# Two sets of score banks, the second unit's steps moved, gates later, and one more buffer for turned weights and three for output

**Profiler page.** One profiled execution on the slowest core, in us unless ns is written; L12 is line 12 of the kernel. 1 busy time (PEld: TensorE's weight loads), 2 busy tenths in 40 slices (PEclk: granted clock), 3 DMA queues, 4 the chain that ended last, 5 costly groups with the idle time before them and its releaser, 6 DMA issues.

```text
span 1298.6 us, 19454 instructions
## 1 busy us (share of the span) xinstructions
PE 1240.6 (96%) x7136; PEld 1025.6 (79%) x7136; DVE 685.4 (53%) x1750; ACT 384.0 (30%) x858; POOL 224.9 (17%) x252
## 2 busy tenths in 40 slices
PE   8989999999999999999999999999688899999988
PEld 8878888888888888888888888888576777787766
DVE  5785474464564563563563233113766666656641
ACT  4452131131132122212212111112434444444445
POOL 3441000000000000000000000014634534543221
PEclk9999999999999999999999999999889999999989
DMA  8731721711712612702701402503457576676632
GB/s 191 182 97 43 145 39 35 148 29 38 148 27 50 139 26 73 126 13 73 132 7 37 98 1 65 114 1 86 124 161 198 153 210 199 179 186 175 187 90 73
DMA packets 344736, 133.05 MB, mean 102 GB/s; under 512 B 240960, under 2 KB 329024, under 8 KB 344640
## 3 DMA queue, kind: packets, MB, share of 16 engines
q1 hardware_dynamic: 296400, 108.85, 34.8%
q10 hardware_dynamic: 48240, 22.94, 7.1%
HBM read 72.10 MB, written 42.86 MB: 89 GB/s over the span
## 4 chain that ended last, share of the span: by engine, by line
PE 81%; DVE 9%; DMA 4%; SPq 3%; ACT 2%; issue 2%; ACTq 0%; DVEq 0%
PE hb L1421 30%; PE yb L1509 29%; PE sc L1421 11%; PE ob L1663 4%; PE pa L1438 3%; PE sc L1629 2%; SPq L662 1%; DVE prob L1363 1%; PE pa L1429 1%; DMA pt<-turned 1%; DVE px L1345 1%; DMA turned<-px 1%; DMA out_dram<-osb 1%; SPq L518 1%; DVE gate L1307 1%
## 5 line engine op out<-in xcount | busy, mean ns | idle before, releaser
L1212 DVE SCALAR_TENSOR_TENSOR hid_lo<-hb,hid_hi 128x512 fp32r<-128x512 f32 x144 | 99.5, 691 | 383.3 <-ACT hid_hi L858 383.3
L858 ACT ACTIVATE hid_hi<-hb 128x512 fp32r<-128x512 f32 x144 | 85.9, 597 | 614.7 <-PE hb L1421 614.7
L1509 PE MATMUL yb<-hid_hi,w_hi 128*128 128x512 f32 x576 | 226.5, 393 | 2.4 <-DVE hid_lo L1212 2.4
L1421 PE MATMUL hb<-xn_hi,w_hi 128*128 128x512 f32 (+1 forms) x580 | 228.1, 393 | 0.0
L1421 PE MATMUL hb<-xn_lo,w_hi 128*128 128x512 f32 (+1 forms) x580 | 225.1, 388 | 0.0
L1421 PE MATMUL hb<-xn_hi,w_lo 128*128 128x512 f32 (+1 forms) x580 | 225.0, 388 | 0.0
L1509 PE MATMUL yb<-hid_hi,w_lo 128*128 128x512 f32 x576 | 224.3, 389 | 0.0
L1509 PE MATMUL yb<-hid_lo,w_hi 128*128 128x512 f32 x576 | 224.1, 389 | 0.0
L1421 PEld LDWEIGHTS hb<-xn_hi,w_hi 128*128 128x128 f32 x580 | 108.9, 188 | 25.6 <-issue 2.2
L1509 PEld LDWEIGHTS yb<-hid_hi,w_hi 128*128 128x128 f32 x576 | 108.1, 188 | 25.0 <-issue 2.8
L985 ACT ACTIVATE prob<-prob,nmax 128x128 f32<-128x128 f32 (+3 forms) x144 | 84.7, 588 | 142.9 <-DVE nmax L1363 131.4
(11 more groups left out here) (207 smaller groups left out, 1882.0 us busy)
## 6 DMA issues: line engine op xcount, KB each, us to landing
qx<-in_q_dram SPq DMA_DIRECT2D x32, 288.0 KB, 5.5
ksb<-in_k_dram SPq DMA_DIRECT2D x8, 1024.0 KB, 5.7
vsb<-in_v_dram SPq DMA_DIRECT2D x32, 256.0 KB, 4.7
stage<-in_moe_w_ch_dram SPq DMA_DIRECT2D x16, 512.0 KB, 4.0
xn_lo<-ksb SPq DMA_DIRECT2D x128, 64.0 KB, 2.0
y_scratch<-ysb SPq DMA_DIRECT2D x32, 256.0 KB, 2.8
ysb<-xsb SPq DMA_DIRECT2D x128, 64.0 KB, 2.1
out_dram<-osb SPq DMA_DIRECT2D x32, 256.0 KB, 2.8
```

What stands on the lines that cost most here:

```text
L858: act.activation(HID[f % 2][0][:], hb[f % 2][:], ACT.Relu).then_inc(sems["hhi_a"], 1)
L1212: dve.scalar_tensor_tensor(out=lo[:], in0=hb[f % 2][:], scalar=0.0, in1=plain(hi[:]), op0=ALU.max, op1=ALU.subtract).then_inc(sems["hlo_v" ...
L1421: ins = pe.matmul(dst, l, r, start=(n == 0), stop=(n == len(terms) - 1))
L1509: ins = pe.matmul(yb[j][:], l, r, start=(f == 0 and m == 0 and not first), stop=(f == FT - 1 and m == 2), skip_group_check=True)
```

**Timings so far.**

| | us |
|---|---|
| median of 3 runs (1300.19 to 1300.74) | 1300.72 |
| the profiled execution, its own time | 1300.94 |
| its span, first to last instruction | 1298.6 |
| TensorE busy (96% of the span) | 1240.6 |
| VectorE busy (53%) | 685.4 |
| ScalarE busy (30%) | 384.0 |
| GpSimd busy (17%) | 224.9 |

**Reference program.**

```python
# 1. linear attention, 8 heads of 64
q_s = exp(q - max(q, -1)); q_s /= sum(q_s, -1) + 1e-9
k_s = exp(k - max(k, 2));  k_s /= sum(k_s, 2) + 1e-9
x = einsum(q_s, einsum(k_s, v))                    # tokens x 512
# 2. normalised MLP, 512 -> 2048 -> 512
x = x + relu(norm(x) * g @ w_ch1) @ w_ch2
# 3. four attention experts of head size 64, two of them kept for a token
logits = x @ w_gate; topk = the 2 largest; w = softmax(logits[topk])
for e in range(4):
    q, k, v = x @ wq[e], x @ wk[e], x @ wv[e]
    scores = where(causal, -1e9, 0.125 * q @ k.T)
    a = exp(scores - max(scores)); a /= sum(a) + 1e-9
    out += w[e] * (a @ v @ wo[e])                  # where e is in topk
```

**Patch.**

1. Scores take `SC[:, 0:2]` and `TB` by turns, pair by pair. A pair's scores wait only for the minima of the pair before the last one. In the last batch, where `TB` is needed, all stays.
2. On VectorE the minimum, and on ScalarE the exponential, of a second unit (odd s) come first in their step, ahead of the evacuation of the last step's fill. Those of a first unit stay where they were.
3. The gates stand at steps 14, 15 and 17, with the exponential between parts two and three at step 15.
4. Four buffers `PX` instead of three; five buffers `osb` instead of two. SyncE's step for the write is one earlier, and comes behind the store in a step. The output weights are split at step 13, behind the same scaling as before.

```diff
@@ buffers
-        PX = [sb(f"px{n}", [P, 2 * CW], F32, st2) for n in range(3)]
+        PX = [sb(f"px{n}", [P, 2 * CW], F32, st2) for n in range(4)]
-        osb = [sb(f"osb{n}", [P, D], F32, st2) for n in range(2)]
+        osb = [sb(f"osb{n}", [P, D], F32, st2) for n in range(NT)]
+        GATES_AT = (14, 15, 17)
@@ banks of the scores
+        def second(n, turn):
+            return unit(n, turn)[1] % 2 == 1
+        TB2 = TB[:].rearrange("p (a c) -> p a c", a=2)
+        def score_banks(n, turn):
+            k = [k for k, us in enumerate(TWOS) if n in us][0]
+            return SC[:, 0:2, :] if turn or k % 2 == 0 else TB2
@@ SyncE, batch
                 for n in range(UNITS):
-                    for k, shift in twos_at(n, 5, first, last):
-                        if not (last and shift == 0):
-                            write_turned(st, shift, k)
                     f = fill_at(n - 1, first, last)
                     if f and f[0][0] == "OUT":
                         out_store(st, -1, f[0][1])
+                    for k, shift in twos_at(n, 4, first, last):
+                        if not (last and shift == 0):
+                            write_turned(st, shift, k)
@@ GpSimd, scale and batch
-                    if nth >= 3:
-                        pool.wait_ge(px_out[nth % 3], 64 * (nth // 3))
+                    if nth >= 4:
+                        pool.wait_ge(px_out[nth % 4], 64 * (nth // 4))
-                    if first and n == 14:
+                    if first and n == 13:
@@ ScalarE, output
-                per = (3, 2)[i % 2] * 16
-                act.wait_ge(o_out[i % 2], st[0] * (2 * per) + ((st[1] + shift) * per + (i // 2 + 1) * 16))
-                act.copy(osb[i % 2][0 : ROWS[t], :], src[0 : ROWS[t], :]).then_inc(sems["osb_a"], 1)
+                if st[1] + shift:
+                    act.wait_ge(o_out[i], 16 * (st[1] + shift))
+                act.copy(osb[i][0 : ROWS[t], :], src[0 : ROWS[t], :]).then_inc(sems["osb_a"], 1)
@@ ScalarE, batch
                 for n in range(STEPS_LAST if last else UNITS):
+                    if n < UNITS and second(n, last):
+                        exponentials(st, n, last)
...
-                    if n < UNITS:
+                    if n < UNITS and not second(n, last):
+                        exponentials(st, n, last)
-                    if n == 11 and not last:
+                    if n == GATES_AT[1] and not last:
                         gate_exp(st, 1)
@@ VectorE, batch
                 for n in range(STEPS_LAST if last else UNITS):
+                    if n < UNITS and second(n, last):
+                        masked(st, n, first, last)
...
-                    if n < UNITS:
+                    if n < UNITS and not second(n, last):
                         masked(st, n, first, last)
...
-                    if not last and n in (10, 11, 13):
-                        gates(st, 1, (10, 11, 13).index(n))
+                    if not last and n in GATES_AT:
+                        gates(st, 1, GATES_AT.index(n))
@@ TensorE, scores
-                if n:
-                    need2(pe, "nmax_v", st, 0, n)
+                free = n if last else n - 2 + (n % NS == 0)
+                if free > 0:
+                    need2(pe, "nmax_v", st, 0, free)
                 elif not first:
-                    need2(pe, "nmax_v", st, -1, UNITS)
+                    need2(pe, "nmax_v", st, -1, UNITS + free)
```

More of the change, by code:

```diff
@@ L687, in _ @@
                 out_store((0, 7), 0, i, OUT_LAST)
-            sp_.wait_ge(o_out[0], 16 * (3 * B + 1))
-            sp_.wait_ge(o_out[1], 16 * (2 * B + 1))
+            for o in o_out:
+                sp_.wait_ge(o, 16 * B)
         @block.gpsimd
@@ L1613, in scores @@
                     need2(pe, "qklo_v", st, 0, 4 * p + 4)
-                if n:
-                    need2(pe, "nmax_v", st, 0, n)
+                free = n if last else n - 2 + (n % NS == 0)
+                if free > 0:
+                    need2(pe, "nmax_v", st, 0, free)
                 elif not first:
-                    need2(pe, "nmax_v", st, -1, UNITS)
+                    need2(pe, "nmax_v", st, -1, UNITS + free)
                 w = keys_of(s)
+                x = score_banks(n, last)
                 if s == NS - 1:
                     for half in range(2):
-                        ins = products(SC[:, half, 0 : S // 2], three([x[:, p, :] for x in QT], [x[:, p, half * S // 2 : (half + 1) * S // 2] for x in K]))
+                        ins = products(x[:, half, 0 : S // 2], three([x[:, p, :] for x in QT], [x[:, p, half * S // 2 : (half + 1) * S // 2] for x in K]))
                     ins.then_inc(sems["s_mm"], 1)
@@ L1628, in scores @@
                             r = slice(e * HD, (e + 1) * HD)
-                            ins = pe.matmul(SC[:, e, 0:w], Q[a][r, p, s // 2 * P : (s // 2 + 1) * P], K[b][r, p, 0:w], start=(m == 0), stop=(m == 2))
+                            ins = pe.matmul(x[:, e, 0:w], Q[a][r, p, s // 2 * P : (s // 2 + 1) * P], K[b][r, p, 0:w], start=(m == 0), stop=(m == 2))
                             if m == 2:
```

34 lines of the change are left out of this document (17 added, 17 removed).

**After the run.** New time over old: 0.9849, so faster.

The changed kernel takes 1280.11 us, the median of four runs (1276.76 to 1284.22), against 1300.45 for four runs of the kernel before beside it: a ratio of 0.9849, 95% interval 0.9815 to 0.9883, so 20 us less. Forecast were 1272 with a range of 1257 to 1287. The sign is right and the time lies in the range; 8 of the forecast 29 us are missing. The profiled execution is the slowest of the four, 1284.22 us with a span of 1282.4.

What follows compares the result with a forecast made beforehand. TensorE was held up by waits in the engines' order of work, no engine being full in the second phase. Gains of 15.5 (batches 1 to 5), 2, 9 and 2.7 sum to 29.2 us, giving 1272; range 1257 to 1287.

Steps and rivals of the forecast that it cites:

- Second unit first: Batches 1 to 5: delaying evacuations costs nothing (0.3 to 0.8 if cover fails); steps 4 and 8 give back 0.2 us.
- rival 3: The change only moves the wait: ScalarE frees banks too late and half the gain stays away, 1286 us; chance 0.14.
- Gates at 14, 15, 17: Batches 1 to 5: gates clear of GpSimd's splits; with the banks this removes step 13's wait, 2.3 us a batch.
- Five output buffers: Steps 13 to 17, batches 1 to 5: ScalarE's 1.23 us store wait and bank waits go, 1.4 us a batch.
- What is late next: Step 17's sum waits for unit 8's block, 8.4 us after turning: 0.8 us charged a batch, bounds 0 and 2.
- The loads of y: Issued behind block 7's write they cost nothing; sharing engines with block 8 stays inside the bound of 0.2 us.
- Batch 0: Ends at about 947.8 instead of 956.88, unit 8 being turned sooner: gain of 9 us, bounds 5 and 11.
- Last batch: Unit 7's exponential goes ahead of a waiting copy, so the next pair's 2.55 us wait goes: gain 2.7, bounds 0 and 5.
- The two rules: Trainium skill pages on GpSimd port locks and DMA time, judged against rows: scalings do not block; round trips take 8.4 us, not 5.
- rival 2: Moved gates are held by GpSimd scalings at steps 15 and 17, 1.5 us a batch given back, 1281 us; chance 0.08.
- rival 1: Block chains do not bind; transfers return 1 to 2 us sooner, nearly 5 us a batch gained, 1258 us; chance 0.13.
- Rival 4: Slower: y's loads fall on block 8 and each of two round trips a batch grows by 3 us, 1308; chance 0.05.

Runs made afterwards that it cites:

- experiment 1: Kernel before with only the gates moved to steps 14, 15, 17: 1289.1 us, ratio 0.9918.
- (2): Kernel before with only the second set of score banks, scores taking them by turns: 1298.67 us, ratio 1.0001.
- (3): Changed kernel with the gates back at steps 10, 11, 13: 1302.42 us, ratio 1.0019.
- (5): Changed kernel with two output buffers, three for turned blocks and SyncE's old order: 1288.42 us, ratio 0.9904.
- Experiment 6: Changed kernel with the second unit's minimum and exponential back behind the evacuations of their step: 1283.2 us, ratio 0.9856.
- (9): Changed kernel with the blocks of units 8 and 17 turned, written and loaded one step sooner: 1263.94 us, ratio 0.9734.
- experiment 10: Changed kernel with the four loads of y spread over steps 8, 10, 12 and 14 of the batch before: 1288.39 us, ratio 0.9919.

**Why the prediction was right, and where it was not.**

**Two sets of score banks.** Right that the minima of steps 4, 8 and 13 stop being waited for. Wrong where it said that with the banks the gates' move takes the 2.3 us of step 13: the gates alone take it (experiment 1), and the banks alone move it to the output banks (2).

**Second unit first, "I cost it at nothing".** Right for batches 1 to 6, where no evacuation is waited for once the gates are moved. Missed: the bank wait of 1.88 us in batch 0, and that this part turns slow gates into slow evacuations (3). That is rival 3; with the gates moved it does not occur.

**Gates at 14, 15, 17.** Right: the operations slow before take 0.13 to 0.24 us each in batches 1 to 5. They met no scaling of GpSimd there either, and that was partly luck of place: with the same steps, experiment 1 has them beside scalings in several batches. The walk through VectorE put the turning of unit 8 at 1035.3, 31.3 us into the batch, and the mean of batches 1 to 5 is 31.3. It missed the small operation of 1.32 us that stands beside a split now, at no harm to this sum.

**Five output buffers, 1.4 us.** Right as a mechanism. Taken from the full change, together with the fourth buffer for turned blocks and SyncE's order, they cost 8 us (5), about 1.4 in each of six batches; how much is theirs alone no run shows.

**What is late next, 0.8 us.** This is the step that failed in size. It took the 8.4 us of unit 17's trip for unit 8's. The trips of unit 8 in the trace of before had taken 9.1 on the average, and take 9.1 in that of after. That it travels among the stores of output and unit 17 does not is the likely reason; it is argued, and no run takes the stores away. So the block lands at 40.4 and not at 39.7, TensorE is there at 38.8 (39.0 forecast), and 1.25 to 2.34 us are lost in batches 1 to 5, 1.9 on the average, not 0.8. In batches 2 (2.34 us) and 6 (2.45) the clock took up to another 1.6 us behind it, which the sum had no term for. Nor had it one for the other side: the kernel before had such falls in batches 3, 4 and 5, of which the change is rid. By an estimate from the 1.5 us of a fall that is a gain of 0.9 us a batch that the forecast hadn't counted. The balance of batches 1 to 5, roughly: 1.05 lost at step 17, 0.67 at step 2, 0.3 to the clock, 0.9 won back, which leaves 1.1 of the 1.2 us a batch that are missing.

**The loads of y, "inside the bound of 0.2".** Wrong. Behind block 7's write they fly with the load of block 6, which takes 4.3 us instead of 3.6, and step 2, which the prediction didn't speak of, waits 0.2 to 1.5 in batches 2 to 5.

**Batch 6, 2.** Lost 1.9: its step 17 waited 2.45 us and lost clock, as batch 2's.

**Batch 0, 9 with bounds 5 and 11.** Gained 4.8. The gates meet the splits of the output weights as forecast, but before them the small operation beside a split (1.32 us at 934.48) holds the minima of units 11 and 12, for which TensorE waits 1.58 at 936.78, and the bank for step 4 costs 1.88. Unit 8 is turned 29.9 us into the batch instead of 26.5, 3.4 later; its trip of 8.2 us is near the 8.4 assumed. The term failed at the turning. Without the second unit's precedence the batch takes 40.78 (6), nearly the forecast, but for another reason than the order alone, as said there.

**Last batch, 2.7 with bounds 0 and 5.** 4.55: the wait of 2.55 is gone, step 4's 0.29 with it; the weighted sum of step 8 starts 1.0 us sooner, at 17.4 us instead of 18.4. Experiment 6 gives the 4.55 back, so all of it hangs on this part. The remainder is at least in part clock: the granted clock over this stretch is 0.94, and was 0.89 before (some 6.8 us of it at the lower level, and 13.6). The sum had no term for that.

**The two rules.** On locks the prediction misread its rows. The 0.94 us at 1032.37 are two scalings, of 0.45 and 0.51 us. The gate operation beside them takes 0.20 to 0.24 us alone; it took 0.34 and ended at 1032.91, 0.09 us behind the first scaling's end at 1032.82: it was held up. The same stands in batch 2 of experiment 1, where the scalings are longer (1035.40 to 1036.21 and 1036.19 to 1036.85):

```profile
1035.40 1.45 POOL L798 TENSOR_SCALAR px<-prob,rrec,g 128x384 f32<-128x384 f32 x2 [3.41 <-DMA turned<-px]
```

```profile
1035.79 0.50 DVE L1311 TENSOR_TENSOR gcmp<-gcmp,before 128x80 f32<-128x80 f32 x1
1036.33 0.61 DVE L1312 TENSOR_TENSOR gcmp<-gcmp 128x80 f32<-128x80 f32 x1
```

Both end 0.09 us behind a scaling; the second takes 0.24 alone, and in all the traces it began inside a scaling 13 times and was held up each time. By the page SBUF — State Buffer of the Trainium skill, section "SBUF: two separate sides", it is held for all of what is left of the scaling. These rows agree with that, and "the trace disagrees" was wrong. Not every operation with two inputs is held up, though. The second comparison of the logits takes its 0.23 us in the same places, and the small product `gate<-gate,grank` its 0.14, inside a scaling from 1038.38 to 1038.95 in the kernel before:

```profile
1038.54 0.14 DVE L1317 TENSOR_TENSOR gate<-gate,grank 128x20 f32<-128x20 f32 x1
```

So rival 2 did not come because no moved gate runs beside a scaling in batches 1 to 6 of the changed kernel, and not because scalings hold nothing up. In batch 0 two of them do (0.51 and 0.61 us). Its price would have been some 0.3 to 0.4 us for each, not 0.94.

On transfers, the estimate from the Trainium skill, DMA: Bandwidth & Descriptors, "Anatomy of one DMA", gave some 5 us for both ways. The page fits transfers that GpSimd issues; those here are issued by SyncE and ScalarE, with others in flight. Measured are 9.1 for unit 8, and rival 1, which needs short trips, is refuted in the changed kernel. With the block turned 2 us sooner (9) the batches come to 43.2, near the 42 that it names, and the time to 1264, but with trips of 9.5 us: its point, that no chain binds, came nearly true there, by another mechanism than its own.

**The number itself.** 1280.1 lies at the late edge of the forecast's range and on rival 2's 1281, whose mechanism did not occur, so the number alone doesn't choose between them; the rows do. And its misses partly cancel. In the profiled run they are 5.8 us in batches 1 to 5, 3.9 in batch 6, 4.2 in batch 0 and 1.0 for the later start of the second phase, less 1.85 that the last batch gained beyond the forecast. Of the signs that it named for itself, batches 1 to 5 came to 45.1 us (43.5 to 44.5 forecast) and batch 0 to 44.0 (near 40).

**Rival 4**, slower by longer trips: the trips of unit 8 stayed at 9.1 us. Those of the other blocks grew, on the average of batches 0 to 5 from 11.3 us to 13.3 for block 6, from 9.0 to 10.4 for block 7 and from 9.5 to 9.9 for unit 17's. For block 6, 1.4 of the 2.0 us is time in which the written block lies in memory until ScalarE issues its load, and only the rest is transfer. The kernel as a whole is faster all the same; experiment 10 shows the mechanism at a larger dose.

**What to carry to other kernels.**

Where several waits end close to each other, each product has a second and a third thing that is nearly late: price the next one by its own rows in the trace of before, not by those of a similar transfer elsewhere, since what else is in flight changes its length (7.3 and 3.4 us for the same load here). Parts of a change are not terms of a sum: here one part was worth 10 us alone and 22 with the rest, two parts did the same work, and the buffers, with SyncE's order, were worth 2 us on top of the first, hardly more than the noise, and 8 on top of the other three. A turning, a write and a load that wait for nobody can be started a step sooner in one line, and that was worth more than half of the change they were found behind.

**What the runs showed that was not expected.**

- Which small VectorE operations a GpSimd split holds up: also ones with a single tensor as input. `rrec<-rsum`, 128x2, took 1.32 us and ended with the split (1025.82 and 1025.80), where it takes 0.12 to 0.17 elsewhere; `grank<-grank`, 128x20, took 1.12 in experiment 3 against 0.18. Others ran inside a split unhindered: `rrec<-rsum` with a single element per partition (128x1) in 0.15 us, reciprocals in 0.15 to 0.17, and in the kernel before this sum over `gcmp`, inside the split from 1034.50 to 1035.90:

```profile
1034.55 0.24 DVE L1313 TENSOR_REDUCE grank<-gcmp 128x20 f32<-128x80 f32 x1
```

- What a wait can cost behind itself: after 2.34 and 2.45 us idle the next 20 products took 3.54 and 3.44 us instead of 2.27, and that batch's granted clock was 0.96; after 1.59 and 2.17 us they took 2.27, and in experiment 10 after 2.74. What decides it the runs do not show. Runs of the change spread over 7.5 us, those of experiment 9, without such waits, over 3.4; that one makes the other is argued, not shown.
- How much a load depends on what flies beside it: the load of block 7, 384 KB, took 7.3 us with y's loads issued 1.2 to 2.7 us ahead of it and 3.4 without. The answers of the trace for these two loads in experiment 9, issued at 997.8 and 1171.4:

```profile
L971 ACTq DMA_DIRECT2D pt<-turned x1: 372/372/372, 997.8 to 997.8; - x1
...
DMA to landing us min/median/max: 7.3/7.3/7.3
```

```profile
L971 ACTq DMA_DIRECT2D pt<-turned x1: 371/371/371, 1171.4 to 1171.4; - x1
...
DMA to landing us min/median/max: 3.4/3.4/3.4
```
